# Attention slots between half products, exponentials ahead of SiLU in ScalarE's order, matmuls of zeros in the head's waits

### What does this kernel compute?

```python
def _attn_ref(q, k, v, n_sink, window):          # 2 x 8 heads, 768 positions, head_dim 64
    scores = (1.0 / np.sqrt(D)) * np.matmul(q, k.transpose(0, 1, 3, 2))
    keep = is_sink | in_window                   # the first 4 keys, and the last 128 positions
    scores = np.where(keep, scores, -1000000000.0)
    scores = scores - np.max(scores, axis=-1, keepdims=True)
    a = np.exp(scores)
    a = a / (np.sum(a, axis=-1, keepdims=True) + 1e-09)
    return np.matmul(a, v)

def _moe_ref(x, w_gate, w_val, w_out):           # "B": x 1536 x 512, d_ff 1536
    g = x @ w_gate
    silu = g * (1.0 / (1.0 + np.exp(-g)))
    return (silu * (x @ w_val)) @ w_out

def _moe2_ref(x, w_in, w_out, alpha):            # "C": d_ff 2048
    h = x @ w_in
    g = np.maximum(h, 0.0) + alpha * np.minimum(h, 0.0)
    return g @ w_out

def reference(...):
    return _moe2_ref(_moe_ref(tokens_by_d_model(_attn_ref(q, k, v))))
```

### What was edited?

The plan is built anew. A whole product becomes two halves of 6 matmuls, which add into the same PSUM bank, and a slot follows, spread evenly over the halves and the `back` quarters. The last quarters of a token block's middle phase are put behind its last slot, where no slot is between them. In the plan of the other engines, the work behind a product or a slot (SiLU, the rest of a hidden value, the rest of x) comes after the next slot where one follows directly; ScalarE has the slot's exponentials ahead of SiLU. The rounding of the attention output x is a plan item of its own, and the rest of the last tile of each block (and of those after it) is taken in two parts. In the head, the sinks' values are loaded before tile 1, split in slots 1, 2, 16 and 17 (before: 6, 10, 13, 16), and TensorE multiplies zeros at the start (9 matmuls), before slot 2 (6) and ahead of the transposes of units 14 and 15 (4 each), into banks that real matmuls overwrite afterwards.

```diff
@@ -844,38 +844,76 @@
 
 
 
     LAG = 3
 
     def slot(w, lo, hi):
         return tuple(u if lo <= u < hi else None for u in range(w, w - LAG - 1, -1))
 
-    chunks, done_blocks = [], 0
-    for s in range(n_steps):
-        st = steps[s][0]
-        chunks += [("front", s, part) for part in range(2 if st == "B" else 1)]
-        while done_blocks < n_blocks and s >= F * done_blocks + (F if phases[order[done_blocks][0]][0] == "B" else F + 1):
-            chunks += [("back", done_blocks, d) for d in range(4)]
+    def front_chunks(s):
+        return [("front", s, (part, half)) for part in range(2 if steps[s][0] == "B" else 1) for half in range(2)]
+    def back_chunks(k):
+        return [("back", k, d) for d in range(4)]
+    chunks, done_blocks, bounds = [], 0, []
+    for k, (n, t) in enumerate(order):
+        if n == 0:
+            bounds.append(len(chunks))
+        for s in range(F * k, F * (k + 1)):
+            chunks += front_chunks(s)
+            if n != W - 1 or t == n_blk_t - 1:
+                late_by = 0 if phases[n][0] == "B" else 1
+                while done_blocks < k and s >= F * (done_blocks + 1) + (late_by if phases[order[done_blocks][0]][0] == "C" else 0):
+                    chunks += back_chunks(done_blocks)
+                    done_blocks += 1
+        if n == W - 1 and t < n_blk_t - 1:
+            bounds.append(len(chunks))
+            chunks += back_chunks(done_blocks)
             done_blocks += 1
     for k in range(done_blocks, n_blocks):
-        chunks += [("back", k, d) for d in range(4)]
-    plan = [("slot", slot(w, 0, early), 0) for w in range(early + LAG)]
-    bounds = [next(n for n, ch in enumerate(chunks) if ch[0] == "front" and ch[1] == F * block_at[0, t])
-              for t in range(n_blk_t)]
-    cost = {"front": 2, "back": 1}
-    w = early
+        chunks += back_chunks(k)
+    items = [("slot", slot(w, 0, early), 0) for w in range(early + LAG)]
+    items.append(("slot", slot(early, early, n_units), 0))
+    w = early + 1
     for t in range(n_blk_t - 1):
-        part = chunks[bounds[t]:bounds[t + 1]]
-        until = early * (t + 2) + LAG
-        todo, first = until - w, w
-        total = sum(cost[ch[0]] for ch in part[:-2])
-        spent = 0
+        part = chunks[bounds[2 * t]:bounds[2 * t + 1]]
+        n_here = early * (t + 2) + LAG - w
+        placed = 0
         for n, ch in enumerate(part):
-            plan.append(ch)
-            spent += cost[ch[0]]
-            while w < until and (w - first) * total < todo * spent:
-                plan.append(("slot", slot(w, early, n_units), 0))
-                w += 1
-    plan += chunks[bounds[-1]:]
+            items.append(ch)
+            while placed < n_here and (placed + 1) * len(part) <= n_here * (n + 1):
+                items.append(("slot", slot(w, early, n_units), 0))
+                placed, w = placed + 1, w + 1
+        items += chunks[bounds[2 * t + 1]:bounds[2 * t + 2]]
+    items += chunks[bounds[-1]:]
+    plan, behind_slot = [], []
+    for n, (what, a, b) in enumerate(items):
+        plan.append((what, a, b))
+        plan += behind_slot
+        behind_slot = []
+        now, later = [], []
+        if what == "front" and b[1] == 1:
+            if steps[a][0] == "B" and b[0] == 0:
+                later = [("silu", a, 0)]
+            else:
+                now, later = [("hidden", a, 0)], [("rest", a, 0)]
+        elif what == "back":
+            now = [("evac", a, b)]
+        elif what == "slot" and a[3] is not None and a[3] % n_pairs == n_pairs - 1:
+            now = [("x", a[3] // n_pairs, 0)]
+            later = [("x_rest", a[3] // n_pairs, 0)]
+        follows = items[n + 1][0] == "slot" if n + 1 < len(items) else False
+        if what == "slot" and (a[3] or 0) >= early - 1:
+            follows = False
+        plan += now
+        if follows:
+            behind_slot = later
+        else:
+            plan += later
 
     ctx = ExitStack()
     with ctx:
@@ -1008,6 +1047,10 @@
 
             return sum(has_prev(e) for e in range(c + 1))
 
+        def x_rests_until(c):
+            return c + 1 + (1 if c >= quads_t - 1 else 0)
         def block_cols(n):
             return slice(n * P, (n + 1) * P)
 
@@ -1034,8 +1077,8 @@
 
             load_quad(0)
             load_piece(0)
+            sp.dma_start(v_sink_raw, vs).then_inc(sink_in, 16)
             load_quad(1)
-            sp.dma_start(v_sink_raw, vs).then_inc(sink_in, 16)
             load_piece(1)
             for c in range(2, RING):
                 load_quad(c)
@@ -1130,13 +1173,15 @@
 
             first_pieces = parts["B"] * F
             halves_split, sinks_split, next_piece = 0, 0, first_pieces
-            for n_slot, (what, units, _) in enumerate(plan):
+            n_slot = -1
+            for what, units, _ in plan:
                 if what != "slot":
                     continue
+                n_slot += 1
                 if units[1] is not None:
                     normalise(units[1])
                 if n_slot < early + LAG:
-                    if n_slot in (6, 10, 13, 16):
+                    if n_slot in (1, 2, early, early + 1):
                         split_v_sink(sinks_split // 2, sinks_split % 2)
                         sinks_split += 1
                     elif halves_split < 2 * first_pieces:
@@ -1177,13 +1222,15 @@
 
             def turn(u):
                 c, g = divmod(u, n_pairs)
-                pe.wait_ge(norm_done, u + 1)
                 if u == 0:
                     pe.wait_ge(pool_own, own["consts"])
                 if before(u, early) >= 0:
                     pe.wait_ge(pt_done, before(u, early) + 1)
                     if before(u, early) % n_pairs == n_pairs - 1 and has_prev(before(u, early) // n_pairs):
                         pe.wait_ge(sink_done, sinks_until(before(u, early) // n_pairs))
+                if u in (early - 2, early - 1):
+                    keep_busy(4, bank(home(u, early), 2))
+                pe.wait_ge(norm_done, u + 1)
                 for h in range(2):
                     last = pe.transpose(turn_ps(u)[:, block_cols(h)], p_sb[:, u % 8, h, n_sink:], ident[:, :])
                 if g == n_pairs - 1 and has_prev(c):
@@ -1198,7 +1245,7 @@
                 if g == 0:
                     pe.wait_ge(v_in[r], 16 * (c // RING + 1))
                     if before(c, quads_t) >= 0:
-                        pe.wait_ge(xlo_done, before(c, quads_t) + 1)
+                        pe.wait_ge(xlo_done, x_rests_until(before(c, quads_t)))
                 pe.wait_ge(pt_done, u + 1)
                 halves_of = ((0, r), (1, (r - 1) % RING)) if has_prev(c) else ((0, r),)
                 for m, ring in halves_of:
@@ -1221,32 +1268,30 @@
             PASSES = ((0, 0), (0, 1), (1, 0))
             w_parts, x_parts, h_parts = (w_hi, w_lo), (x_hi, x_lo), (h_hi, h_lo)
 
-            def front(s, part):
+            def front(s, part, half):
                 st, n, t, f, k = steps[s]
-                if (n, t) in ((n, 0),) or t == 0:
+                if t == 0 and half == 0:
                     pe.wait_ge(split_done, piece_of[n, f, part] + 1)
                 if st == "B":
                     if n == 0 and f == 0 and part == 0:
-                        pe.wait_ge(xlo_done, quads_t * (t + 1))
-                    if s >= 1:
+                        pe.wait_ge(xlo_done, x_rests_until(quads_t * (t + 1) - 1) - (1 if t == half == 0 else 0))
+                    if s >= 1 and half == 0:
                         same = s - 1 if s <= F * dense else s - 2
                         if s != F * dense + 1:
                             (pe.wait_ge(act_done, same + 1) if part == 0 else pe.wait_ge(prod_done, same + 1))
-                else:
+                elif half == 0:
                     if n == n_b and f == 0:
                         pe.wait_ge(x2lo_done, 4 * (t + 1))
                     pe.wait_ge(prod_done, max(s - 3, min(s - 1, n_steps_b)))
                 ps = front_ps(s, part)
-                for kk in range(n_k):
+                for kk in range(half * n_k // 2, (half + 1) * n_k // 2):
                     for a, b in PASSES:
                         last = pe.matmul(ps, w_parts[a][:, n % W, f, part, kk * P:(kk + 1) * P],
                                          x_parts[b][:, kk, t * TB:(t + 1) * TB],
                                          start=kk == 0 and (a, b) == (0, 0),
                                          stop=kk == n_k - 1 and (a, b) == (1, 0))
-                if st == "B" and part == 0:
-                    last.then_inc(gate_done, 1)
-                else:
-                    last.then_inc(front_done, 1)
+                if half == 1:
+                    last.then_inc(gate_done if st == "B" and part == 0 else front_done, 1)
 
             def back(k, d):
                 n, t = order[k]
@@ -1275,15 +1320,27 @@
                                          stop=f == F - 1 and (a, b) == (1, 0))
                 last.then_inc(back_done, 1)
 
```

(80 more changed lines are left out.)

### What does the profiler show before the change?

One profiled execution on the slowest core, in us unless ns is written; L12 is line 12 of the kernel. 1 busy time (PEld: TensorE's weight loads), 2 busy tenths in 40 slices (PEclk: granted clock), 3 DMA queues, 4 the chain that ended last, 5 costly groups with the idle time before them and its releaser, 6 DMA issues.

```text
span 707.4 us, 8525 instructions
## 1 busy us (share of the span) xinstructions
PE 669.0 (95%) x3170; PEld 522.6 (74%) x3170; DVE 358.5 (51%) x628; ACT 174.7 (25%) x454; POOL 172.6 (24%) x228
## 2 busy tenths in 40 slices
PE   5887887799999999999999999999999999999998
PEld 3455555576766878888888888888888888888886
DVE  4551455445455234333333345756656656566565
ACT  4433454433645211111111132211111101111110
POOL 6561454111111016642202204013040321300000
PEclk9976998889999999999999999999999999999999
DMA  8131132101100003320100101001010201000013
GB/s 277 62 107 55 49 105 76 45 16 31 61 1 1 0 31 88 92 62 30 31 1 30 31 1 44 16 15 45 16 45 16 59 16 46 0 1 1 0 50 130
DMA packets 21609, 31.46 MB, mean 44 GB/s; under 512 B 2016, under 2 KB 8160, under 8 KB 21568
## 3 DMA queue, kind: packets, MB, share of 16 engines
q1 hardware_dynamic: 21424, 30.65, 14.0%
q10 hardware_dynamic: 144, 0.26, 0.1%
HBM read 27.76 MB, written 3.15 MB: 44 GB/s over the span
## 4 chain that ended last, share of the span: by engine, by line
PE 87%; ACT 4%; DVE 3%; issue 3%; SPq 1%; DMA 1%; POOL 1%; DVEq 0%; ACTq 0%; POOLq 0%
PE ffn_ps L1242 27%; PE att_ps L1242 18%; PE ffn_ps L1274 18%; PE att_ps L1274 14%; PE att_ps L1207 2%; PE att_ps L1175 2%; PE att_ps L1188 1%; ACT scratch L1298 1%; DMA raw_weights<-pieces 1%; ACT L1298 1%; PE ffn_ps L1207 1%; DVE h_sb L1420 1%; DVE top L1377 1%; ACT h_hi L1322 1%; PE ffn_ps L1175 1%
## 5 line engine op out<-in xcount | busy, mean ns | idle before, releaser
L1322 ACT ACTIVATE h_hi<-h_sb 128x512 fp32r<-128x512 f32 x84 | 53.1, 632 | 317.9 <-DVE h_sb L1430 221.7
L1099 POOL CAST w_hi<-raw_weights 128x512 fp32r<-128x512 f32 (+1 forms) x74 | 47.2, 638 | 297.7 <-PE ffn_ps L1242 155.9
L1242 PE MATMUL ffn_ps<-x_hi,w_hi 128*128 128x512 f32 x288 | 116.8, 406 | 1.5 <-DVE x_lo L1411 1.5
L1242 PE MATMUL ffn_ps<-x_lo,w_hi 128*128 128x512 f32 x288 | 115.0, 399 | 0.0
L1242 PE MATMUL ffn_ps<-x_hi,w_lo 128*128 128x512 f32 x288 | 114.6, 398 | 0.0
L1435 DVE TENSOR_TENSOR h_lo<-h_sb,h_hi 128x512 fp32r<-128x512 f32 x84 | 67.4, 802 | 58.7 <-ACT h_hi L1322 58.7
L1100 POOL TENSOR_TENSOR w_lo<-raw_weights,w_hi 128x512 fp32r<-128x512 f32 (+1 forms) x74 | 88.7, 1198 | 5.9
L1242 PE MATMUL att_ps<-x_hi,w_hi 128*128 128x512 f32 x192 | 74.7, 389 | 0.0
L1242 PE MATMUL att_ps<-x_lo,w_hi 128*128 128x512 f32 x192 | 74.7, 389 | 0.0
L1242 PE MATMUL att_ps<-x_hi,w_lo 128*128 128x512 f32 x192 | 74.7, 389 | 0.0
L1242 PEld LDWEIGHTS ffn_ps<-x_hi,w_hi 128*128 128x128 f32 x288 | 55.9, 194 | 15.4 <-issue 4.1
(11 more groups left out here) (108 smaller groups left out, 1045.0 us busy)
## 6 DMA issues: line engine op xcount, KB each, us to landing
raw_weights<-pieces SPq DMA_DIRECT2D x68, 256.0 KB, 2.7
k_sb<-kt SPq DMA_DIRECT2D x12, 264.0 KB, 3.4
v_sb<-vt SPq DMA_DIRECT2D x12, 256.0 KB, 2.7
out<-scratch SPq DMA_DIRECT2D x12, 256.0 KB, 2.0
q_sb<-qt SPq DMA_DIRECT2D x11, 256.0 KB, 3.5
scratch<-vs SPq DMA_DIRECT2D x1, 384.0 KB, 6.5
q_sb<-qt ACTq DMA_DIRECT2D x1, 256.0 KB, 2.6
alpha<-alpha_t SPq DMA_DIRECT2D x1, 8.0 KB, 7.0
```

The costliest lines, as they stand in the source:

```text
L1099: chain(pool.tensor_copy(hi, raw[:, j % n_raw, at]))
L1242: last = pe.matmul(ps, w_parts[a][:, n % W, f, part, kk * P:(kk + 1) * P], x_parts[b][:, kk, t * TB:(t + 1) * TB], start=kk == 0 and (a, b ...
L1322: act.activation(h_hi[:, s % n_h, :], h_sb[:, s % 2, :], ACT.Copy).then_inc(hhi_done, 1)
```

### How fast was the old version?

| | before |
|---|---|
| time, median of 3 runs | 706.1 us (705.83 to 706.39) |
| profiled execution: time, span | 709.12 us, 707.4 us |
| PE busy | 669.0 us (95%), 3170 matmuls |
| PEld, DVE, ACT, POOL busy | 522.6, 358.5, 174.7, 172.6 us |
| mean granted clock of TensorE | 0.969 |
| instructions | 8525 |

### What was predicted before the run?

TensorE was taken to bound the kernel, with 42.3 us of idle time and ungranted clock to win before 240 us. 706.1 - 13 (idle) - 8.5 (clock) - 4 (head) = 680.6, predicted as 681 us, 8 times in 10 between 669 and 693.

### What happened to the run time?

The kernel now needs 3.4% less time.

| | before | after |
|---|---|---|
| time, median | 705.97 us (703.47 to 706.39, 4 runs) | 681.99 us (678.30 to 683.89, 4 runs) |
| ratio, 95% interval | | 0.9661 (0.9615 to 0.9708) |
| profiled execution: time, span | 709.12 us, 707.4 us | 682.01 us, 680.3 us |
| mean granted clock of TensorE | 0.969 | 0.985 |
| first feed-forward product starts | 54.1 us | 46.7 us |

A forecast was written before the change was run, and what follows sets the result against it.

The forecast's parts named there:

- Idle time in the mixed stretch: From 54 to 144 us, three quarters of TensorE's 17.6 us of idle time would be won: 13 us.
- Clock in the mixed stretch: From 54 to 144 us, two thirds of the 13.0 us lost to clock not granted would be won: 8.5 us.
- Half products between single slots put TensorE work into it: In the score buffer's loop, half products between slots would give TensorE work; no size of its own.
- The loop: One score buffer: a unit's scores, mask, maximum and exponentials must end before the next scores start; 1.28 us function change inside.
- Exponentials ahead of SiLU take the SiLU out of it: In ScalarE's order, exponentials first would remove SiLU from the score buffer's loop where they met; no size of its own.
- The head: From 18 to 54 us, earlier split of sinks' values ends a 2.5 us wait, zeros hold the clock: 4 of 11.7 us.
- The rest of the kernel: From 240 us on, TensorE is busy 463.6 of 468 us at clock 1.00; the change leaves it as it is.
- The slower side: Engines wait on each other at every slot; 144 to 240 us runs at 0.82 too: 19 us more, about 718 us; chance 0.05.

### Why was the prediction right?

The forecast was 681 us and the kernel took 681.99 us; 25.5 us of gain were forecast in three terms, and 24.0 us came by the medians. The terms below are read from two profiled executions that are 27.1 us apart, so they add up to 3 us too much. The main cause of the gain is that attention slots no longer stand directly behind each other. With one score buffer, the second of two such slots holds TensorE until mask, maximum, bias, a change of function and exponentials of the first are through, and in most cases the clock falls behind the wait. The kernel before had five such pairs, and TensorE waited 3.53, 2.83, 3.24, 3.59 and 3.40 us at them, 16.6 of its 20.8 idle us in the mixed stretch (in which slots and products alternate). The changed kernel has none. And with nothing put off behind a slot, 17 pairs made out of single slots took the kernel from 681.6 to 749.7 us, with 38.3 us more idle time and 30.8 us more busy time for the same matmuls, which is the clock. That the five pairs are most of the gain follows from these waits; the kernel before with the pairs alone taken apart was not built, and a kernel with three pairs was only 2.4 us longer in the mixed stretch than the changed one.

- **Idle time in the mixed stretch, forecast 13 us.** Right, and a little too large: 20.8 us fell to 10.3, a gain of 10.5 us.
- **Clock in the mixed stretch, forecast 8.5 us because the clock was lost around those waits.** Right in size: busy time fell from 177.1 to 168.0 us, 9.1 us, of which an estimated 0.8 us is the scores of a slot that moved into the head. In the main the clock follows the waits: product matmuls take 0.63 instead of 0.39 us behind each of the five. But not all of it does. The first product, ahead of the first pair, already ran at 0.50, since the head ended at the lower level; it took 5.4 us, a later one 3.0 us. And the clock was up at the first product when only the head was changed, but was at 0.92 over this stretch all the same.
- **"Half products between single slots put TensorE work into it."** The loop was the right one, the halves are the smaller share. With slots behind whole products only, the kernel took 685.3 us, and the mixed stretch 180.6 against 178.2 us. Most of the gain needs only single slots.
- **"Exponentials ahead of SiLU take the SiLU out of it."** Wrong, and this is the step that failed. With SiLU back ahead of the exponentials the changed kernel took 675.1 us, 6.9 us less, and the mixed stretch 172.1 us instead of 178.2. Put behind the exponentials, SiLU comes late for VectorE, which stood 15.8 us at the product with it, while the next unit's mask was behind that product in its fixed order; the rounding of x, behind SiLU on ScalarE, came late as well. At two such places TensorE then waited 2.2 and 1.7 us, and its clock fell behind both (0.57 and 0.66 in the 4 to 5 us that follow); with SiLU first it was 1.00 throughout. ScalarE had the time: with SiLU first its wait for the maximum is 44.6 us in this stretch, in the changed order 61.0 us. The prediction counted ScalarE's loop alone and not who waits for SiLU. This loss did not show in the total because something that the prediction had not counted gained as much: the rests of x and of hidden values that VectorE puts off behind a slot, 6.5 us (681.6 us with nothing put off, 675.1 us with the rests alone).
- **The head, forecast 4 us by the earlier split and the zeros.** 7.4 us came, and mostly not by them. With the loads and splits of the old head and no zeros, the changed kernel started its first product at 47.1 us, against 54.1 before and 46.7 with everything, and four kernels with the changed head's code range from 44.4 to 46.9 us. The larger part is the rest of x put off by one slot, which the prediction did not name: three kernels with the same head but the rest of x taken at once started the first product at 49.4 to 51.5 us, 4.5 us later in the mean. In the kernel before that edit alone moved it to 51.4 us. The zeros and the sinks' items alone in the kernel before moved it to 48.1 us and saved about 4 us, but they overlap with the plan. Without the zeros the changed kernel took 682.8 us, no measurable loss. Not taken apart is what the split of one rest of x in two brings, which the change makes for the last tile of the first block and, other than its description says, for no tile after it.
- **The rest of the kernel, forecast unchanged.** Right: 455.4 us from the third token block on, before and after.
- **The slower side: all mixed work at a clock of 0.82, about 718 us.** It did not come: the clock was 0.98. The engines' waiting on each other, its mechanism, is there, in the late SiLU, but at 7 us. Its sum, 706.1 and 19 us more, gives 725 us; the 718 us take off some 7 us of gain that it does not name.

So the total was right with two errors that cancelled, which is luck: the late SiLU as a gain where it is a loss of about 7 us, and the order of the rests left out, a gain of about as much.

### What carries over to other kernels?

Where a short chain through several engines runs over a single buffer, spread its units so that no two are adjacent; one adjacent pair cost up to about 4 us here, nearly half of it in TensorE's clock behind the wait. Before an item is moved back in an in-order engine, ask who waits for its result and what stands behind that wait in the other engine's order: SiLU looked off the path and cost 7 us when it was late, while the rests of x and of hidden values, which VectorE puts off, gained 6.5 us by the same move. When a change bundles several moves, undo them one at a time even when the total is as forecast; with its ScalarE order alone undone, the change takes 675.1 us instead of 682.0.

### What did the runs show of the hardware?

The granted clock can read 1.00 where the matmuls are slow. In the kernel before, TensorE's row for 12 to 27 us has a granted clock of 1.00:

```profile
12.00:27.00 15.00, 14.31 (x64) 1.00 0.43 139
```

but the same four score matmuls take 1.24 us there and 0.71 us at nearly the same time in the kernel with the most zeros (SiLU first and 12 more of them; the kernel before, then that one; start, us, operation):

```profile
19.68 1.24 PE L1175 MATMUL ffn_ps<-k_sb,q_sb 64*128 64x260 f32 x4
```

```profile
18.45 0.71 PE L1220 MATMUL ffn_ps<-k_sb,q_sb 64*128 64x260 f32 x4
```

So this part of the head of the kernel before ran at the lower of the two levels (1.2 instead of 2.4 GHz) although the row says 1.00, and the clock term of the prediction, which took the granted clock as the row has it, missed that part. The durations of like matmuls are the better witness here. The Trainium skill, page TensorE: Matmul & The Clock Gate, section Part 1: The HAM clock gate (the "warmup" mystery), says that the throttled state is the default and that activity releases it, and warns that the clock events in a trace can be unreliable; the durations here agree with both.

A wait costs more than its length: with its slots in 17 pairs the kernel with nothing put off idled 38.3 us more in the mixed stretch (48.0 against 9.6 us) and spent 30.8 us more on the same matmuls, at a granted clock of 0.83 instead of 1.00. And whether matmuls of zeros help depends on what lies between them: with 23 of them and 1.8 us of idle time from 9 to 12 us, the changed kernel's clock was at 0.50 from 15 to 21 us, though one execution of the same head had 0.90 there; with 12 more, ahead of the transposes of units 0, 1 and 2, TensorE had no idle time from 9 to 15 us and the clock stayed at 1.00. The first product came 1.6 us earlier with them, which is no more than heads of the same code differ by.
